# Attention and two MLPs on one core: the first MLP's down-product with the tokens standing, y turned by VectorE

## The diff under test

The down-product holds a 128x128 block of g (128 tokens) and lets 512 columns of w_out pass: three banks with the tokens on the partitions, in place of four with the model on them. VectorE turns the three banks into `y_stage` in blocks of 32x32; the rest of the turn, block by block, is in the store: 16 DMAs per tile, all by SyncE, in runs of 32 values (128 bytes), four of them per head's step in the loop. `y_dram` has another layout, read back in runs of 128 values. The last two tiles' stores move from ScalarE's queue to SyncE's. With `acc[3]` free, the up-product has two banks in tile 0 as well, and waits for the bend before the last instead of the last one. In tile 0 VectorE's low part of x comes a step later; the last pair's is made by GpSimd before tile 1.

```diff
-        y_stage = at("y_stage", YS, [P, KT, TOK])
+        y_stage = at("y_stage", YS, [P, GROUPS, MODEL])          # GROUPS = 3
-        def up_bank(first_tile, j):
-            if first_tile:
-                return h_ps if j else acc[3]
-            return pt_ps if j % 2 else h_ps
+        def up_bank(j):
+            return acc[3] if j % 2 else h_ps
...
# SyncE: stores
-            def store_y(t):
-                sp.wait_ge(y_act_done, t + 1)
-                sp.wait_ge(y_dve_done, t + 1)
-                sp.dma_start(y_dram[:, :, bass.ds(t * TOK, TOK)], y_stage[:, :, :]).then_inc(y_stored, 16)
+            def store_y(t, q):
+                rows = y_stage[CHUNK * q:CHUNK * (q + 1)].rearrange("p g (k m b) -> p m g k b", m=QUADS, b=CHUNK)
+                for m in range(QUADS):
+                    sp.dma_start(y_dram[CHUNK * m:CHUNK * (m + 1), bass.ds(t * GROUPS, GROUPS), :,
+                                        CHUNK * q:CHUNK * (q + 1)], rows[:, m]).then_inc(y_stored, 16)
             with sp.Fori(1, TILES - 2) as t:
-                store_y(t - 1)
+                sp.wait_ge(y_turned, t * GROUPS)
                 for c in range(HEADS):
+                    if c < QUADS:
+                        store_y(t - 1, c)
                     load_unit((t + 1) * HEADS + (c + 4), c % 2)
...
             load_y_first()
+            sp.wait_ge(y_turned, (TILES - 1) * GROUPS)
+            for q in range(QUADS):
+                store_y(TILES - 2, q)
             load_ab(0)
...
                     if n == 1:
                         load_wo()
+                        sp.wait_ge(y_turned, TILES * GROUPS)
+                        for q in range(QUADS):
+                            store_y(TILES - 1, q)
                         load_wo_last()
...
# GpSimd, between tile 0 and tile 1
             nc.gpsimd.memset(pt_turned[:, :, :], 0.0).then_inc(turned_cleared, 1)
+            lo_x(2 * HEADS - 1, HEADS - 1, parity(1) * KT * TOK)
...
# TensorE: up and down
-                if not first_tile:
+                if not first_tile or j >= 2:
                     pe.wait_ge(g_done, n - 1)
-                elif j >= 2:
-                    pe.wait_ge(g_done, n)
...
-                elif j == 0:
-                    pe.wait_ge(y_act_done, t)
-                    pe.wait_ge(y_dve_done, t)
                 w = slot(2 * j + 1)
-                for f in range(KT):
-                    c = slice(f * P, (f + 1) * P)
-                    last = three(acc[f][:, 0:TOK], w[:, 0, c], w[:, 1, c], g_hi[:, j % 2], g_lo[:, j % 2],
+                for i in range(GROUPS):
+                    if j == 0 and not first_tile:
+                        pe.wait_ge(y_turned, t * GROUPS - (GROUPS - 1 - i))
+                    m = slice(i * P, (i + 1) * P)
+                    last = three(acc[i][:, :], g_hi[:, j % 2, m], g_lo[:, j % 2, m], w[:, 0], w[:, 1],
                                  j == 0, j == CH1 - 1)
...
# ScalarE: empty_y and store_y are gone. VectorE:
             def empty_y(t):
                 dve.wait_ge(down_done, (t + 1) * CH1)
-                    dve.wait_ge(y_stored, t * 16)
-                nc.vector.tensor_copy(y_stage[:, 2], acc[2][:, 0:TOK])
-                nc.vector.tensor_copy(y_stage[:, 3], acc[3][:, 0:TOK]).then_inc(y_dve_done, 1)
+                    dve.wait_ge(y_stored, t * Y_STORES)             # Y_STORES = 256
+                for i in range(GROUPS):
+                    nc.vector.transpose(y_stage[:, i], acc[i][:, :]).then_inc(y_turned, 1)
...
# VectorE in tile 0
                     if first:
+                        if c % 2 == 0:
+                            split_x_pair(u - 1, c - 1, x_at)
                         bend(t, 2 * c + 1, first)
                     if more:
                         normalise(u + 1, (c + 1) % 2)
                     if first:
                         lo_g(t, 2 * c + 1)
-                        if c % 2:
-                            split_x_pair(u, c, x_at)
...
-    y_dram = nc.dram_tensor("y_dram", (P, KT, BATCH * SEQ), F32, kind="Internal").ap()
+    y_dram = nc.dram_tensor("y_dram", (P, BATCH * SEQ // P, KT, P), F32, kind="Internal").ap()
```

More of the change, by code:

```diff
@@ L67 @@
 HALF = TOK // 2
+GROUPS = TOK // P
+QUADS = P // CHUNK
+Y_STORES = 16 * QUADS * QUADS
 V_SLOTS = 4
@@ L239, in attention_mlp_kernel @@
         down_done = sem("down_done")
-        y_act_done = sem("y_act_done")
-        y_dve_done = sem("y_dve_done")
+        y_turned = sem("y_turned")
         y_stored = sem("y_stored")
@@ L544, in _, with y_rows @@
                         load_w(n + W_STAGE + W_MORE)
-            def store_y(t):
-                sp.wait_ge(y_act_done, t + 1)
-                sp.wait_ge(y_dve_done, t + 1)
-                sp.dma_start(y_dram[:, :, bass.ds(t * TOK, TOK)], y_stage[:, :, :]).then_inc(y_stored, 16)
+            def store_y(t, q):
[3 more added lines that the diff above has]
+                                        CHUNK * q:CHUNK * (q + 1)], rows[:, m]).then_inc(y_stored, 16)
             with sp.Fori(1, TILES - 2) as t:
-                store_y(t - 1)
+                sp.wait_ge(y_turned, t * GROUPS)
                 for c in range(HEADS):
+                    if c < QUADS:
+                        store_y(t - 1, c)
                     load_unit((t + 1) * HEADS + (c + 4), c % 2)
-            store_y(TILES - 3)
+            sp.wait_ge(y_turned, (TILES - 2) * GROUPS)
             for c in range(HEADS - 4):
+                store_y(TILES - 3, c)
                 load_unit((TILES - 1) * HEADS + c + 4, c % 2)
             def y_part(s, q, h):
-                return y_dram.rearrange("p (h q) n -> p h q n", h=2)[:, h:h + 1, q, s * TOK2:(s + 1) * TOK2]
+                return y_dram[:, s * TOK2 // P:(s + 1) * TOK2 // P, 2 * h + q, :]
+            def y_rows(y_in):
+                return y_in.rearrange("p t (g n) -> p (t g) n", n=P)
             def load_y_first():
-                sp.wait_ge(y_stored, 16 * 3)
+                sp.wait_ge(y_stored, Y_STORES * 3)
                 sp.wait_ge(up_done, (TILES - 1) * CH1)
@@ L566, in load_y_first @@
                 for h in range(2):
-                    sp.dma_start(y_in0[:, 2 * h:2 * h + 2].rearrange("p (h t) c -> p h (t c)", h=1), y_part(0, 0, h))\
+                    sp.dma_start(y_rows(y_in0[:, 2 * h:2 * h + 2]), y_part(0, 0, h))\
                         .then_inc(y_first[0], 16)
                 for h, y_in1 in enumerate((y_in1a, y_in1b)):
-                    sp.dma_start(y_in1.rearrange("p (h t) c -> p h (t c)", h=1), y_part(0, 1, h))\
+                    sp.dma_start(y_rows(y_in1), y_part(0, 1, h))\
                         .then_inc(y_first[1], 16)
@@ L574, in load_y @@
                 if q == 0:
-                    sp.wait_ge(y_stored, 16 * TILES)
+                    sp.wait_ge(y_stored, Y_STORES * TILES)
                     sp.wait_ge(ws_lo_done, PRODUCTS * PAIRS2 * s)
@@ L579, in load_y @@
                 for h in range(2):
-                    sp.dma_start(wr[:, 2 * h:2 * h + 2].rearrange("p (h t) c -> p h (t c)", h=1), y_part(s, q, h))\
+                    sp.dma_start(y_rows(wr[:, 2 * h:2 * h + 2]), y_part(s, q, h))\
                         .then_inc(y_loaded, 16)
@@ L931, in up @@
                 n = t * CH1 + j
-                h = up_bank(first_tile, j)
-                if not first_tile:
+                h = up_bank(j)
+                if not first_tile or j >= 2:
                     pe.wait_ge(g_done, n - 1)
-                elif j >= 2:
-                    pe.wait_ge(g_done, n)
                 if first_tile:
@@ L1031, in _ @@
             tile(0, 2)
-            pe.wait_ge(g_done, CH1)
             with pe.Fori(1, TILES - 2) as t:
@@ L1077, in product @@
                     else:
-                        pe.wait_ge(y_act_done, TILES)
+                        pe.wait_ge(y_turned, TILES * GROUPS)
                 elif k == K_M5:
@@ L1110, in bank_ready @@
                     else:
-                        pe.wait_ge(y_dve_done, TILES)
+                        pe.wait_ge(y_turned, TILES * GROUPS)
                 else:
@@ L1149, in _ @@
                                 if mat:
-                                    pe.wait_ge(g_done, TILES * CH1)
+                                    pe.wait_ge(g_done, TILES * CH1 - 1)
                                 open_bank(y_ps[mat], mat)
@@ L1240, in bend @@
                     act.wait_ge(g_done, n)
-                nc.scalar.activation(g_neg[:, :], up_bank(first_tile, j)[:, 0:TOK], ACT.Relu, scale=-1.0).then_inc(neg_part, 1)
+                nc.scalar.activation(g_neg[:, :], up_bank(j)[:, 0:TOK], ACT.Relu, scale=-1.0).then_inc(neg_part, 1)
             def hi_g(t, j, first_tile):
@@ L1249, in hi_g @@
                 nc.scalar.activation(g_hi[:, j % 2], g_raw[:, :], ACT.Copy).then_inc(g_hi_done, 1)
[L1251 to L1262, removed]
             def tile(t, attention):
@@ L1302, in tile @@
                         continue
-                    if c == 0 and not first:
```

(15 more changed lines are left out.)

## The program it belongs to

```python
def reference(q, k, v, mem_k, mem_v, w_in, w_out, alpha, w_a, w_b, w_out2):
    # chunked local attention with 8 memory keys: 4 batches, 8 heads, 768 tokens, head_dim 64
    x = attention(q, k, v, mem_k, mem_v)           # (3072, 512)
    h = x @ w_in                                   # 3072 x 512 @ 512 x 2048
    g = np.maximum(h, 0.0) + alpha * np.minimum(h, 0.0)
    y = g @ w_out                                  # 3072 x 2048 @ 2048 x 512
    return ((y @ w_a) * (y @ w_b)) @ w_out2        # 512 x 1536 twice, 1536 x 512
```

## The kernel as it stood

| | |
|---|---|
| time, median of 3 | 1134.12 us |
| profiled execution | 1134.74 us, span 1132.9 us |
| TensorE (PE) busy | 1126.9 us, 99%; 6,006 matmuls; granted clock 1.00 |
| VectorE (DVE) busy | 868.5 us, 77% |
| ScalarE (ACT) busy | 643.2 us, 57% |
| GpSimd (POOL) busy | 427.5 us, 38%, none of it after 620 us |
| DMA | 35,800 packets, 130.72 MB; under 512 B 3,472 |
| the chain that ended last | PE 94%, POOL 3%, DMA 1%, DVE 1%, ACT 1%, issue 1% |

### One profiled run, no edit

How to read it: one execution, slowest core, us unless ns; L and a number is a source line. 1 busy time by engine, 2 the same in 40 slices (tenths; PEclk the granted TensorE clock), 3 DMA queues, 4 the chain that set the end, 5 groups by cost and what they waited for, 6 DMA issues and landing times.

```text
span 1132.9 us, 18870 instructions
## 1 busy us (share of the span) xinstructions
PE 1126.9 (99%) x6006; PEld 1028.7 (91%) x6007; DVE 868.5 (77%) x2090; ACT 643.2 (57%) x1502; POOL 427.5 (38%) x405
## 2 busy tenths in 40 slices
PE   9999999999999999999999999999999999999998
PEld 7999999999999999999999888888888888888887
DVE  6888888888888888888444798997666897666675
ACT  7876656566666565655344555565445565444453
POOL 6997777777777776775244000000000000000000
PEclk9999999999999999999999999999999999999999
DMA  8353212112121121220212645578211178211054
GB/s 293 120 182 107 84 64 91 63 62 91 63 91 62 63 91 62 81 82 12 104 38 71 227 149 213 205 252 284 77 53 59 38 247 273 94 40 73 1 192 162
DMA packets 35800, 130.72 MB, mean 115 GB/s; under 512 B 3472, under 2 KB 7952, under 8 KB 33424
## 3 DMA queue, kind: packets, MB, share of 16 engines
q1 hardware_dynamic: 34528, 128.14, 33.2%
q10 hardware_dynamic: 1200, 1.70, 0.4%
HBM read 106.24 MB, written 23.59 MB: 115 GB/s over the span
## 4 chain that ended last, share of the span: by engine, by line
PE 94%; POOL 3%; DMA 1%; DVE 1%; issue 1%; ACT 1%; SPq 0%; DVEq 0%; POOLq 0%; ACTq 0%
PE bank L833 15%; PE bank L835 15%; PE bank L834 15%; PE bank L839 10%; PE bank L840 10%; PE bank L841 10%; PE pair_ps L839 5%; PE pair_ps L840 5%; PE pair_ps L841 5%; PE pair_ps L853 2%; PE pair_ps L924 2%; POOL w_first L730 1%; POOL kq L715 0%; DMA y_stage<-w 0%; DMA pairs_early<-pairs 0%
## 5 line engine op out<-in xcount | busy, mean ns | idle before, releaser
L774 POOL TENSOR_TENSOR g_lo<-g_raw,g_hi 128x384 fp32r<-128x384 f32 x96 | 97.5, 1016 | 78.8 <-ACT g_hi L1249 78.8
L840 PE MATMUL bank<-yc,ws 128*128 128x512 f32 x324 | 126.0, 389 | 0.0
L839 PE MATMUL bank<-yc,ws 128*128 128x512 f32 x324 | 126.0, 389 | 0.0
L841 PE MATMUL bank<-yc,ws 128*128 128x512 f32 x324 | 126.0, 389 | 0.0
L1249 ACT ACTIVATE g_hi<-g_raw 128x384 fp32r<-128x384 f32 x128 | 67.3, 526 | 92.2 <-DVE g_raw L1625 88.9
L1581 DVE STREAM_TRANSPOSE pt_turned<-prob 32x128 f32<-32x128 f32 x384 | 115.5, 301 | 4.6
L1211 ACT ACTIVATE prob<-prob,neg_max 96x128 f32<-96x128 f32 x220 | 85.7, 391 | 45.4 <-DVE neg_max L1555 45.2
L1625 DVE SCALAR_TENSOR_TENSOR g_raw<-g_neg,al,bank 128x384 f32<-128x384 f32 x128 | 78.7, 614 | 42.6 <-ACT g_neg L1241 39.6
L1241 ACT ACTIVATE g_neg<-bank 128x384 f32<-128x384 f32 x128 | 62.9, 491 | 81.0 <-PE bank L835 80.5
L1419 ACT ACTIVATE p_split<-p_all 128x512 fp32r<-128x512 f32 x126 | 77.2, 630 | 53.1 <-PE bank L841 39.3
L1601 DVE TENSOR_REDUCE x_raw<-pair_ps 64x384 f32<-64x768 f32 x56 | 53.2, 950 | 60.7 <-PE pair_ps L924 60.6
(11 more groups left out here) (197 smaller groups left out, 3227.6 us busy)
## 6 DMA issues: line engine op xcount, KB each, us to landing
wo_parts<-wo_dram SPq DMA_DIRECT2D x42, 768.0 KB, 4.8
u_raw<-units SPq DMA_DIRECT2D x53, 576.0 KB, 3.7
wr<-w_ab SPq DMA_DIRECT2D x18, 1024.0 KB, 5.1
wo_dram<-wo_stage SPq DMA_DIRECT2D x14, 768.0 KB, 8.7
y_dram<-y_stage SPq DMA_DIRECT2D x6, 768.0 KB, 4.2
out<-o_stage SPq DMA_DIRECT2D x9, 512.0 KB, 4.7
y_stage<-w SPq DMA_DIRECT2D x16, 256.0 KB, 2.9
wr<-y_dram SPq DMA_DIRECT2D x8, 512.0 KB, 5.6
```

The source lines that it names most:

```text
L774: nc.gpsimd.tensor_tensor(g_lo[:, j % 2], g_raw[:, :], g_hi[:, j % 2].bitcast(F32), ALU.subtract)\
L839: nc.tensor.matmul(out_ap, w_hi, m_hi, start=first, stop=False, skip_group_check=True)
L840: nc.tensor.matmul(out_ap, w_hi, m_lo, start=False, stop=False, skip_group_check=True)
L841: return nc.tensor.matmul(out_ap, w_lo, m_hi, start=False, stop=True, skip_group_check=True)
```

## Expected

TensorE, busy 99% of the span, was taken to bound the kernel. 1134.1 - 6.2 (down-product) - 1 (tile 0) + 4 (stores) gave about 1131 us; predicted 1130.5 us, range 1125.5 to 1138.5.

## Measured

The kernel needs nearly the same time, 0.19% more.

The kernel after took 1136.77 us (median of 13 runs, 1136.40 to 1138.25) against 1135.14 us for the kernel before (13 runs, 1133.86 to 1136.12). The ratio is 1.0019, 95% interval 1.0011 to 1.0026 (it is estimated from the single runs, and isn't the quotient of the medians): a small loss, where a small gain was forecast. Five of the 13 runs of the kernel after took 1137.8 to 1138.3 us, all at the full granted clock; the trace is of the fastest run (1136.40 us), and what makes those five longer is not known.

What follows compares the result with a forecast made beforehand.

Steps and rivals of the forecast that it cites:

- What bounds the kernel: Whole kernel: TensorE is the limit, busy 99% of the span, its matmuls without a gap from tile 1 on.
- The gain per step: Down-product: 9 matmuls of 512 columns instead of 12 of 384, 2.03 us instead of 2.08; about 6.2 us less over 128 steps.
- The step that failed: Down-product: each 512-column matmul was put at 0.226 us, the pace of 443 such matmuls filling 100 us.
- The stores: Last tile's store, taking 12 to 23 us, delays pair 2's weights: a wait of 2 to 13 us, taken as 4.
- The packet's price: Stores' 128-byte runs: each put at half to all of the 60 ns of a packet of some 1.4 KB.
- VectorE's turning, hidden: Emptying the banks: three transposes take 2 to 3.5 us; VectorE's 1 to 2 us more per tile mostly hidden in slack.
- Tile 0, 1 us: Tile 0: up-products no longer wait for the bend just before them, a gain of 1 us.
- The sum: Whole kernel: 1134.1 - 6.2 - 1 + 4, about 1131 us.
- The counter-case put at 1140 us: Stores: a 128-byte packet costs as much as a large one, second MLP waits 13 us; slower overall had chance 0.26.

## Looking back

### Why the prediction was wrong

**What bounds the kernel: right.** TensorE was said to be the limit, with no gap from tile 1 on. It still is: busy for 1129.2 of 1134.6 us, and but for two short waits in tile 1 its distances in tiles 1 to 7 are those of its matmuls.

**The gain per step, 6.2 us in all: the mechanism was right, the size a little off.** The prediction set 9 matmuls of 512 columns against 12 of 384. It took 0.226 us for one of 512 columns from the count in a stretch of 100 us, and 0.173 for one of 384; these figures give 5.7 us in 128 steps, not the 6.2 that it entered. The trace's starts lie 226.7 ns apart, and 173.3 for 384 columns: both have 13.3 ns on top of columns / 2.4. Nine for twelve then save 40 ns per step, 5.1 us in 128 steps. The Trainium skill's page "TensorE: Matmul & The Clock Gate" (section "Back-to-back issue gap") gives about 2.5 ns on top of columns / 2.4 for an isolated matmul at the full clock. In this trace, where each matmul of a full stream has a weight load of its own, it is 13.3 ns, and the measurement decides.

**The step that failed: that a matmul of 512 columns costs the same between matmuls of 384 as it does among its own kind.** This is the main cause of the loss. After a change from 512 to 384 columns the next six matmuls took 26 ns more than at their own pace, after a change from 384 to 512 the next nine took 41 ns more (27 where small products of the attention stand between). That is 57 ns per step against a saving of 40, 7.3 us against 5.1 in 128 steps. The runs showed that it is the width and not the exchange of roles, the transposes or the stores. With g still standing, the transposes and the stores in place, but 384 columns in every step except a tile's first, the borders were flat and the kernel took 1134.4 us, against 1134.7 for the kernel before in the same session (ratio 1.0002, interval 0.9993 to 1.0012). With w_out standing as before and 512 columns in the down-product alone, the kernel took 1136.3 us, a ratio of 1.0016 (1.0006 to 1.0025), with the excess in the same places. With 512 columns in both products the borders were flat at 226.7 ns; that kernel took 1130.3 us, held back in part by waits for g's low part. Why TensorE needs several matmuls to find its pace again stays open.

The profile before had the sign already. Behind the small products of the attention (192 columns) the first three up-matmuls took 28, 3 and 9 ns more than the rest. It even had this very change of width, once: tile 7's last down-product, still of 384 columns there, stands between products of the second MLP, of 512. TensorE's timeline of the kernel before:

```profile
616.02 0.39 PE L841 MATMUL bank<-yc,ws 128*128 128x512 f32 x1
616.24 0.33 PE L833 MATMUL bank<-g_hi,w_later 128*128 128x384 f32 x1
616.41 0.34 PE L834 MATMUL bank<-g_lo,w_later 128*128 128x384 f32 x1
616.59 0.34 PE L835 MATMUL bank<-g_hi,w_later 128*128 128x384 f32 x1
616.77 0.35 PE L833 MATMUL bank<-g_hi,w_later 128*128 128x384 f32 x1
616.95 0.34 PE L834 MATMUL bank<-g_lo,w_later 128*128 128x384 f32 x1
```

In the trace the first six distances are 171, 175, 177, 185, 176 and 182 ns, 26 more than at the flat pace, and the nine matmuls of 512 columns behind it took 40 ns more. Those are the kernel after's excesses, within a nanosecond each, in a kernel without the change. In the kernel after this place is flat, since all is 512 columns wide there. The prediction looked only at distances in the middle of a run.

**The stores, 4 us and up to 13: wrong in size, right in place.** The prediction said that the last tile's 6,144 runs of 128 bytes would hold up the weights of the second MLP: at 30 to 60 ns per packet the store would take 12 to 23 us and be over at 641 to 652 us. A packet of 128 bytes took 13 ns (median of 49,152) against 65 ns for one of 1,536, so a tile's 384 per engine cost some 5 us of each engine. SyncE's queue needed 13.8 us to issue the 16 transfers, but the packets moved within 8.3 us and the store was over at 637 us. The weights came 0.9 us later in relation to TensorE, and TensorE didn't wait: the 4 us in the sum were 0. The packet's price had been bounded from below by half that of a large one; nothing in the profile bore that bound out.

**VectorE's turning, hidden: right but for one place.** One transpose of 128x512 took 0.67 us and three 1.91, where 0.7 to 1.2 and 2 to 3.5 had been put. In tiles 2 to 7 no wait of TensorE shows. In tile 1 TensorE stood 0.37 us for the softmax's maxima (0.20 in the kernel before) and then 0.4 us for g's low part (nothing before): VectorE had started 0.8 us ahead of the kernel before, spent 0.9 us more on emptying the banks, and so handed on the next g no earlier than before.

**Tile 0, 1 us: half right, and of no use.** The prediction gave 1 us for the wait of each up-product for the bend just before it. Tile 0's last down-product did begin 1.0 us earlier, but at the end of tile 1 the lead was 0.2 us: 0.6 us went into the two waits in tile 1, the rest into the changes of width. With tile 0's old order of waits and low parts put back the lead in tile 0 was still 0.8 us and the kernel took 1136.7 us, the same as with the new one, so the new order was worth 0.2 us in tile 0 and nothing at the end.

**The sum.** By TensorE's starts: tiles 0 and 1 gain 0.2 us, tiles 2 to 7 lose 1.7, the last down-product, which no longer changes the width, gains 0.1, the second MLP loses 0.3; together 1.7 us, which is the difference of the spans (1134.6 - 1132.9) and close to that of the medians (1.6 us). The counter-case put at 1140 us rested on the stores; the loss came by another way. That 1136.8 us still lies within the stated range, 1125.5 to 1138.5, is luck: the range was wide for the stores' sake, and the term that cost the time was not in the sum.

### What to carry to other kernels

Where TensorE runs without a gap, count what a matmul costs by the distance of starts in the sequence in which it will stand, its neighbours included, and not among its own kind. Every matmul less of the same total of columns saves 13 ns, but here every change of width between products took back 26 to 41 ns: widen all products of the loop or none. When the gain per step is tens of nanoseconds, look at the first few matmuls behind an existing change of width before you trust the sum. And a lead that TensorE gains in one stage is kept only if the engines that feed it gain it too: here VectorE's longer emptying used it up one tile later.

### What the runs showed of the hardware

- A change of the passing width (384 to 512 columns and back, fp32r, a new standing operand for each matmul) disturbed the distances of the next five to nine matmuls in a pattern that repeated to the nanosecond from step to step: -2 +2 +4 +12 +3 +8 ns into 384 columns, +2 +7 +9 -3 +4 +9 +2 +6 +4 into 512. It was the same with either operand standing, and it is in the kernel before too, around its one such change.
- Packets of 128 bytes from on-chip memory to HBM took 13 ns each (median), a fifth of one of 1,536 bytes: small runs cost 0.1 ns per byte here against 0.04.
- A 32x32-block transpose of 128x512 fp32 out of PSUM took VectorE 0.67 us, as a plain pass over 512 columns does (0.69 us).
